# A fused attention, expert and cosine layer: turns of the expert tiles by VectorE, one loop per expert, and x rows in another order of features

**Trace summary.** How to read it: one execution, slowest core, us unless ns; L and a number is a source line. 1 busy time by engine, 2 the same in 40 slices (tenths; PEclk the granted TensorE clock), 3 DMA queues, 4 the chain that set the end, 5 groups by cost and what they waited for, 6 DMA issues and landing times.

```text
span 519.8 us, 10988 instructions
## 1 busy us (share of the span) xinstructions
PE 458.9 (88%) x4241; PEld 363.7 (70%) x4241; DVE 289.8 (56%) x706; ACT 211.7 (41%) x450; POOL 79.5 (15%) x161
## 2 busy tenths in 40 slices
PE   0788999358899969695999999999999999999996
PEld 0566777354567646494778888888888888888884
DVE  2798685500000005564488877576677677665664
ACT  0467657102333423202354444444544544444443
POOL 5455321035142213140000000000000000000000
PEclk9999789568999988987999999999999999999999
DMA  9979879999999689817000000033000002000002
GB/s 220 229 234 242 276 212 361 386 396 365 313 378 404 251 279 380 301 63 243 3 0 0 2 0 2 0 122 121 1 0 2 1 1 81 1 0 0 1 0 82
DMA packets 36143, 77.36 MB, mean 149 GB/s; under 512 B 4416, under 2 KB 15680, under 8 KB 36096
## 3 DMA queue, kind: packets, MB, share of 16 engines
q1 hardware_dynamic: 32800, 69.89, 40.4%
q0 software_dynamic: 1760, 4.98, 3.0%
q10 hardware_dynamic: 1536, 1.84, 1.1%
HBM read 65.95 MB, written 10.75 MB: 148 GB/s over the span
## 4 chain that ended last, share of the span: by engine, by line
PE 49%; DVE 2%; issue 1%; DMA 1%; ACT 1%; POOL 1%; POOLq 0%; ACTq 0%; DVEq 0%
PE bank L1137 16%; PE bank L1138 16%; PE bank L1139 16%; PE bank L1237 1%; DMA y_stage<-y_tokens 1%; DVE reduced L969 1%; DVE reduced L972 1%; POOL y_tokens L547 1%; DMA y_tokens<-y_out,row_of_slot_now 0%; ACT h_copy L691 0%; ACT turns L688 0%; DVE reduced L975 0%; DVE x_tile L946 0%; DVE gT_lo L984 0%; POOL row_of_slot_now L540 0%
## 5 line engine op out<-in xcount | busy, mean ns | idle before, releaser
L1137 PE MATMUL bank<-x2T,win_hi 128*128 128x512 f32 x192 | 76.4, 398 | 1.4 <-DVE x2T L952 1.4
L1137 PE MATMUL bank<-wout_hi,gT_hi 128*128 128x512 f32 x192 | 75.0, 391 | 2.9 <-DVE gT_lo L984 2.9
L1138 PE MATMUL bank<-x2T,win_hi 128*128 128x512 f32 x192 | 75.5, 393 | 0.0
L1139 PE MATMUL bank<-x2T,win_lo 128*128 128x512 f32 x192 | 75.4, 393 | 0.0
L1139 PE MATMUL bank<-wout_hi,gT_lo 128*128 128x512 f32 x192 | 74.8, 389 | 0.0
L1138 PE MATMUL bank<-wout_lo,gT_hi 128*128 128x512 f32 x192 | 74.8, 389 | 0.0
L695 ACT ACTIVATE turns<-reduced,half_pi 128x512 f32<-128x512 f32 x48 | 34.8, 724 | 73.9 <-DVE reduced L975 73.9
L688 ACT ACTIVATE turns<-bank,quarter 128x512 f32<-128x512 f32 x48 | 33.0, 688 | 71.1 <-PE bank L1139 71.1
L914 DVE CAST win_hi<-w_slot 128x1024 fp32r<-128x1024 f32 x8 | 5.5, 692 | 94.7 <-PE bank L1202 94.2
L965 DVE TENSOR_SCALAR turns<-turns 128x512 f32<-128x512 f32 x48 | 20.5, 426 | 60.4 <-ACT turns L688 60.4
L567 ACT ACTIVATE prob<-neg_scores,neg_max 128x120 f32<-128x120 f32 x96 | 30.0, 384 | 38.3 <-DVE neg_max L761 38.3
(11 more groups left out here) (152 smaller groups left out, 683.9 us busy)
## 6 DMA issues: line engine op xcount, KB each, us to landing
w_slot<-weights SPq DMA_DIRECT2D x80, 512.0 KB, 7.1
k_padded<-k_T SPq DMA_DIRECT2D x8, 384.0 KB, 6.1
v_tok<-v_pairs SPq DMA_DIRECT2D x8, 384.0 KB, 8.4
v_window<-v_pairs SPq DMA_DIRECT2D x8, 384.0 KB, 4.6
y_tokens<-zeros SPq DMA_DIRECT2D x6, 512.0 KB, 7.7
x_tile<-x_plain SPq DMA_DIRECT2D x12, 256.0 KB, 4.5
out<-out_stage SPq DMA_DIRECT2D x12, 256.0 KB, 2.1
q<-q_T SPq DMA_DIRECT2D x7, 384.0 KB, 7.3
```

The lines of the kernel that those rows point to most:

```text
L1137: te.matmul(out_ap, a[0], b[0], start=start, stop=False)
L1138: te.matmul(out_ap, a[0], b[1], start=False, stop=False)
L1139: return te.matmul(out_ap, a[1], b[0], start=False, stop=stop)
```

**Starting point.**

| what | before |
|---|---|
| median of 3 runs | 518.84 us (518.22 to 519.07) |
| profiled execution, its own time | 521.56 us |
| its span | 519.8 us |
| TensorE (PE) busy | 458.9 us, 88% |
| VectorE (DVE) busy | 289.8 us, 56% |
| ScalarE (ACT) busy | 211.7 us, 41% |
| GpSimd (POOL) busy | 79.5 us, 15% |
| mean granted TensorE clock | 0.943 |

**Computes.**

```python
# attention over (2, 8, 768, 64): a window of +-15 keys and 24 block summaries per query
k_sum = k.reshape(B, H, nb, 32, D).max(axis=3);  v_sum = v.reshape(B, H, nb, 32, D).mean(axis=3)
a = softmax(concat([masked local scores, q @ k_sum.T * scale + log(32)]))
x = (a @ concat([v, v_sum])) as (1536, 512)

# experts: 8 of them, 512 -> 1024 -> 512, one per token, and tokens with x @ w_skip <= 0 take none
logits = x[do] @ w_gate;  e_idx = argmax(logits);  gate = softmax(logits)[e_idx]
y[mask] = gate[mask, None] * (np.maximum(xc[mask] @ w1[e], 0.0) @ w2[e])
out[do] = x[do] + y

# last layer, 512 -> 2048 -> 512
h = x @ w_in;  g = h * np.cos(h);  return g @ w_out
```

**Change tried.** x rows are kept with each quarter of 128 features holding 32 of every 128; a tile's 32 tokens are gathered as 128 quarters of rows, which lie on 128 partitions, and VectorE transposes them in squares of 32. The hidden rows are made in two halves, each with its own ReLU, VectorE transpose and half of the second product. The weights stay as stored and are read with strides. All tiles of an expert run in one loop, first and second product in the same pass. GpSimd gathers the tile four ahead before it scatters the result of each tile. The transposes of the attention and of the last stage become products of 32 columns with the identity. The splits of w_in and w_out start later and are shared between ScalarE and VectorE. x is stored in 4 transfers instead of 6. The diff, cut:

```diff
-EARLY = 5
-SPLIT = {5: 5, 7: 6, 8: 7}
+WIN_SLOT = 3
+WIN_LOW = {2: 5, 3: 6, 5: 7}
+WOUT_HIGH = {2: 2, 4: 3, 6: 4, 8: 5, 10: 6, 11: 7}
+WOUT_LOW = {4: 2, 6: 3, 8: 4, 10: 5, 11: 6, 13: 7}
...
+        def turned(t, c):
+            return x_tok[:, t, :].rearrange("p (q c i) -> p q c i", q=CG, c=KC)[:, :, c, :]
...
-        xg = at("x_sorted", b, [P, NBLK, DM])
+        xg = at("x_sorted", b, [P, CG, P])
+        x_now = at("x_one_tile", b + 2 * KB, [P, P])
...
+            xq = xd.rearrange("t (q f) -> (t q) f", q=CG)
+            for j in range(CG):
+                pool.indirect_dma_start(xg[:, j, :], None, xq,
+                                        bass.IndirectOffsetOnAxis(ap=gidx[:, 0, j:j + 1].bitcast(U32), axis=0))\
+                    .then_inc(gathered[j], 16)
+            for j in range(2):
+                pool.wait_ge(gathered[j], 16)
+                pool.sem_inc(x_ready, 1)
...
+            def block_of_tiles(k):
                 for j in range(CG):
+                    pool.wait_ge(xt_ready, CG * k + (j + 1))
+                    g.tensor_copy(gidx_now[:, j:j + 1], gidx[:, bass.ds(k + 1, 1), j:j + 1].rearrange("p o q -> p (o q)"))\
+                        .then_inc(gidx_copied, 1)
+                    pool.wait_ge(gidx_copied, CG * k + (j + 1))
+                    pool.sem_inc(gidx_taken, 1)
+                    pool.indirect_dma_start(xg[:, j, :], None, xq,
+                                            bass.IndirectOffsetOnAxis(ap=gidx_now[:, j:j + 1].bitcast(U32), axis=0))\
+                        .then_inc(gathered[j], 16)
+                    pool.wait_ge(gathered[(j + 2) % CG], 16 * (k + (1 if j < 2 else 2)))
+                    pool.sem_inc(x_ready, 1)
                     ge(pool, y_stored[j], 16 * k)
                     g.tensor_copy(idx_now[:, j:j + 1], idx4[:, bass.ds(k, 1), j:j + 1].rearrange("p o q -> p (o q)"))\
                         .then_inc(idx_copied, 1)
                     pool.indirect_dma_start(yd, bass.IndirectOffsetOnAxis(ap=idx_now[:, j:j + 1].bitcast(U32), axis=0),
                                             y_out[:, j, :], None).then_inc(y_stored[j], 16)
-            scatter_block(0)
...
...
+            def relu(n, u):
+                act.wait_ge(h_ready[u], n + 1)
+                sc.activation(hid[u][:, :], h_ps[u][:, 0:P], ACT.Relu).then_inc(relu_done[u], 1)
...
-            copy_hT(0)
+            for u in range(2):
+                relu(0, u)
             with act.Fori(1, ntiles) as n:
-                copy_block(n + 1)
-                relu(n)
-                copy_xT(n + 1)
+                relu(n, 0)
                 copy_y(n)
-                copy_hT(n)
+                relu(n, 1)
...
+            def win_high(c):
+                chunk_wait(act, WIN_SLOT, 1, c)
+                sc.activation(win_hi[:, c, :], wslot[WIN_SLOT][:, c, :], ACT.Copy).then_inc(win_hi_act, 1)
+            def wout_high(c):
+                chunk_wait(act, 0, 2, c)
+                sc.activation(wout_hi[:, c, :], wslot[0][:, c, :], ACT.Copy).then_inc(wout_hi_done, 1)
+            act.wait_ge(expert_done, 7)
+            for c in range(KC, NCH):
+                win_high(c)
...
                 copy_x2(q, 0, q, None)
+            for c in range(2):
+                wout_high(c)
...
+                    if g == 0 and f in WOUT_HIGH:
+                        wout_high(WOUT_HIGH[f])
...
-                f = P * (i % PPB)
-                v.tensor_tensor(x_tok[:, t:t + TPS, f:f + P].rearrange("p t (h d) -> p t h d", h=2),
-                                both[:, :, 1:1 + 2 * D].rearrange("p t (h d) -> p t h d", h=2),
-                                rinv[:, par, :, :].rearrange("p t (h o) -> p t h o", o=1).broadcast_to([P, TPS, 2, D]),
-                                ALU.mult).then_inc(x_done, 1)
+                for u in range(TPS):
+                    last = v.tensor_tensor(turned(t + u, i % PPB).rearrange("p (h e) i -> p h e i", h=2),
+                                           both[:, u, 1:1 + 2 * D].rearrange("p (h e i) -> p h e i", h=2, i=MT),
+                                           rinv[:, par, u, :].rearrange("p (h o n) -> p h o n", o=1, n=1)
+                                           .broadcast_to([P, 2, D // MT, MT]), ALU.mult)
+                last.then_inc(x_done, 1)
...
+            dve.wait_ge(gidx_spread, 1)
+            v.tensor_scalar(gidx[:, 0:NBLK, :], gidx_ps[:, 0:CG * NBLK].rearrange("p (q k) -> p k q", q=CG), float(CG),
+                            group_col[:, :], ALU.mult, ALU.add).then_inc(gidx_ready, 1)
...
+            def take_x(n):
+                dve.wait_ge(x_ready, n + 1)
+                v.tensor_copy(x_now[:, :], xg[:, bass.ds(n % CG, 1), :].rearrange("p o f -> p (o f)")).then_inc(x_taken, 1)
+            def turn_x(n):
+                dve.wait_ge(x_taken, n)
+                v.transpose(xTt[:, :, :].rearrange("p c q -> p (c q)"), x_now[:, :]).then_inc(xt_ready, 1)
+            def turn_hidden(n, u):
+                dve.wait_ge(relu_done[u], n + 1)
+                v.transpose(hT[u][:, :, :].rearrange("p c q -> p (c q)"), hid[u][:, :]).then_inc(ht_ready[u], 1)
+            dve.wait_ge(base_ready, 1)
+            last_tile = dve.value_load(base[0:1, E:E + 1], min_val=E, max_val=MAXT) - 1
+            dve.wait_ge(x_ready, 1)
+            v.transpose(xTt[:, :, :].rearrange("p c q -> p (c q)"), xg[:, 0, :]).then_inc(xt_ready, 1)
+            with dve.Fori(0, last_tile) as n:
+                turn_hidden(n, 0)
+                take_x(n + 1)
+                turn_hidden(n, 1)
+                turn_x(n + 1)
+            turn_hidden(last_tile, 0)
+            turn_hidden(last_tile, 1)
+            dve.sem_inc(xt_ready, CG - 1)
...
             dve.wait_ge(expert_done, 7)
-            for c in range(EARLY):
-                wout_split(c)
+            for c in range(KC):
+                chunk_wait(dve, WIN_SLOT, 1, c)
+                v.tensor_copy(win_hi[:, c, :], wslot[WIN_SLOT][:, c, :]).then_inc(win_hi_done, 1)
+                win_low(c, win_hi_done, c + 1)
...
+            win_low(KC, win_hi_act, 1)
+            for c in range(2):
+                wout_low(c)
...
-                    if g == 0 and f in SPLIT:
-                        wout_split(SPLIT[f])
+                    if g == 0 and f in WIN_LOW:
+                        win_low(WIN_LOW[f], win_hi_act, WIN_LOW[f] - KC + 1)
+                    if g == 0 and f in WOUT_LOW:
+                        wout_low(WOUT_LOW[f])
...
-                f = P * (i % PPB)
                 for u in range(TPS):
-                    last = te.transpose(xt_ps[par][:, P * u:P * (u + 1)], x_tok[:, t + u, f:f + P], ident[:, :])
+                    for q in range(CG):
+                        o = P * q + MT * (i % PPB)
+                        last = te.matmul(xt_ps[par][MT * q:MT * (q + 1), P * u:P * (u + 1)], x_tok[:, t + u, o:o + MT],
+                                         ident[:, :], start=True, stop=True)
...
+            def first_product(n, e, u):
+                if u == 0:
...
                 for c in range(KC):
-                    last = te.transpose(xb_ps[:, P * c:P * (c + 1)], x[:, P * c:P * (c + 1)], ident[:, :])
-                last.then_inc(t1_ready, 1)
-            def first_product(n, e):
-                primed(pe, xt_ready, n + 1)
-                primed(pe, relu_done, n)
+                    cols = w[:, c, :].rearrange("p (m g i) -> p m g i", g=CG, i=MT)
+                    for g in range(CG):
+                        last = te.matmul(h_ps[u][MT * g:MT * (g + 1), 0:P], xTt[:, c, :], cols[:, KC * u:KC * (u + 1), g, :],
+                                         start=(c == 0), stop=(c == KC - 1))
+                last.then_inc(h_ready[u], 1)
...
+                pe.wait_ge(ht_ready[u], n + 1)
+                if u == 0:
+                    primed(pe, y_copied, n)
                 w = wslot[SLOT_OF[e]]
...
-            def second_product(n, e):
...
-                        last = te.matmul(y_ps[MT * g:MT * (g + 1), 0:P], hT[:, k % JC, MT * (k // JC):MT * (k // JC + 1)],
-                                         w[:, KC + k // 2, o:o + P], start=(k == 0), stop=(k == CG * JC - 1))
-                last.then_inc(y_ready, 1)
+                        rows = w[:, KC + (KC * u + c) // 2, DM * (c % 2):DM * (c % 2 + 1)]
+                        last = te.matmul(y_ps[MT * g:MT * (g + 1), 0:P], hT[u][:, c, :],
+                                         rows.rearrange("p (c q i) -> p c q i", c=KC, q=CG)[:, :, g, :],
+                                         start=(u == 0 and c == 0), stop=(u == 1 and c == KC - 1))
+                if u == 1:
+                    last.then_inc(y_ready, 1)
...
-            transpose_block(0)
             for e in range(E):
                 weights_wait(pe, e, 0)
-                tile(first[e], e, e - 1 if e else None)
-                weights_wait(pe, e, 1)
-                with pe.If(first[e] + 1 < first[e + 1]):
```

(112 more changed lines are left out.)

39 lines of the change are left out of this document (5 added, 34 removed).

**Effect.** The edit saved 2.8% of the run time.

The kernel with the change took 503.43 us (median of 4 runs, 502.56 to 505.49) beside 518.53 us (517.68 to 519.07) for the kernel before on the same chip: a ratio of 0.9716, interval 0.9681 to 0.9751, 15.1 us less. The forecast was 513 us.

A forecast was written before the change was run, and what follows sets the result against it. The prediction took TensorE to limit the expert stage before the change; it summed 18 saved there + 3 for the first tile - 4 - 5 - 4 - 2 given back = 6 us off, so 513 us, range 502 to 521.

The forecast's parts named there:

- A tile would take 4.5 us: Expert stage: two GpSimd pairs of index copy and scatter or gather take 4.1 us, with waits 4.5 us a tile.
- the tile term: Expert stage: 18 tiles at 4.5 us are 81 us, where they took TensorE 85 us at 4.7 us each.
- Stalls and half clock: Expert stage, where TensorE jumps between experts' code: about 10 us of stalls and cold start left, stage 91 us instead of 109.
- The way through ScalarE and VectorE: Each expert tile: the way by ScalarE and VectorE is hidden behind the other half product, about 0.98 us.
- The first tile would start 3 us earlier: Start of the expert stage: one small gather awaited instead of four block gathers issued 1.25 us apart, saving 3 us.
- the attention would lose 4 us: Attention stage: VectorE's division of a step split into two instructions loses some 4 us over 24 steps.
- The two padded tiles: Behind the last expert tile: each padded tile needs a gather too, 4 us on the chain to the last stage.
- The turns by 16 products: Turns by 16 small products cost about 0.4 us more for each of 12 tiles, 5 us.
- the splits moved to the last stage: Last stage: splits of weights moved there delay its first slots by 2 us.
- the givebacks: Outside the expert stage: padded tiles, turns, attention and splits, less the earlier first tile, 12 us net given back.

**Why the prediction was wrong.**

The kernel became 15.1 us faster and not 6, because the expert stage shrank from 108.9 to 81.8 us and not to 91. The main cause is TensorE's shorter tile together with its fewer pauses: from tile to tile it took 3.76 us instead of 4.70, 16.9 us over 18 tiles, and the rest of the stage (pauses, half clock, first and last tile, expert ends) fell from 24.3 to 14.1 us, 10.2 us. A kernel between the two shows what each is worth when the other is there: the changed kernel with six idle transposes in each tile put back on TensorE. The view of busy time by stretch, cut at tenths of a us, has TensorE's sum first.

The kernel before:

```profile
116.40:225.40 109.00, 94.37 (x1851) 64.13 (x1851) 19.50 (x22) 33.54 (x89) 31.30 (x44) 0.92 0.89 326
```

The changed kernel with the transposes put back as a load:

```profile
114.60:207.80 93.20, 88.66 (x2426) 75.16 (x2426) 20.08 (x74) 13.38 (x53) 41.99 (x71) 0.98 0.93 348
```

The changed kernel:

```profile
117.60:199.50 81.90, 72.70 (x2321) 64.81 (x2320) 21.93 (x75) 13.54 (x53) 43.08 (x70) 1.00 1.00 376
```

**Fewer pauses and a fuller clock: 15.8 us (109.0 to 93.2) at the same TensorE load.** Steps of 4.73 us in the second kernel against 4.70 in the first show that the load is the same. Idle time of TensorE fell from 14.6 to 4.5 us, and its busy time from 94.4 to 88.7 us with the granted clock, 0.92 and 0.98: after a pause of 4.35 us, for instance, the next product had taken 3.64 us instead of 1.93. What this rests on is the one loop for each expert. With the written-out tile and the jumped-over loop put back alone, the changed kernel took 528.3 us for 503.4, with four pauses of 4.0 to 4.8 us, each at such a jump and each with an instruction packet landing 1.4 to 1.6 us before its end; with a jump over 320 instructions that never run it took 532.3 us. But the 15.8 us aren't the loop's alone. In the kernel before, two pauses stood at jumped-over loops, 5.9 us, and the half clock behind the longer one cost 2.5: 8.4 us. The rest is 1.9 us less in pauses inside products, 2.2 us of waits for ScalarE that are gone, and products that ran at half clock for reasons of their own: the first one of the stage, behind a wait for the gather (3.47 us for 1.93), and the last one, behind a wait for ScalarE (3.64 for 1.96). And given one loop for each expert alone, the kernel before lost all its pauses without a releaser (12.3 us) and gained nothing, 520.8 us for 520.9, because the second product then waited 0.87 us in every tile for ScalarE. The loop pays only where the tile's own chain is hidden, here behind the other half's products.

**The turns taken off TensorE: 11.3 us (93.2 to 81.9).** TensorE's busy time fell by 16.0 us and 4.7 us of it came back as idle time, since the pauses grew when the tiles got shorter. In kernel time, putting them back cost 9.6 us.

So the turns are worth 11 to 17 us of the stage and the pauses and the clock 10 to 16, by the order in which they are taken. The turns taken off the kernel before alone weren't tried.

Point by point:

- *A tile would take 4.5 us, since GpSimd gathers and scatters in 4.1 and waits besides. This is the step that failed.* It took 3.76 us in the expert with five tiles and 4.06 in the one with six, so the tile term was 18 x 0.2 = 3.6 us in the forecast, and by the steps it was 18 x 0.94 = 16.9 (11.3 by the turns put back). GpSimd's 4.1 us were right (4.07 measured). But its time isn't the step's: four tiles of x and four of y lie between it and TensorE, 18 tiles are few, and TensorE's pauses let it catch up. Only in the third expert, after 7 tiles, did TensorE come down to GpSimd's pace. GpSimd's waits beyond its 4.07 us were for the results of TensorE's tiles, 10.4 us in five of them: time in which it was ahead, not time that TensorE waited.
- *Stalls and half clock would fall from 24 to about 10 us.* After the change the stage is 18 x 3.76 = 67.7 us and 14.1 more. About 9.5 of them are pauses and the slower first tile, where 10 were forecast; the rest is GpSimd's hold on the long expert (1.3) and the short matmul at each expert's end (0.47, seven times). The size was right, the place half: the jump from one expert's code to the next accounts for 5.9 of the 12.3 us of pauses before, and these went. The other 6.4 us stood inside second products and stayed, as 6.7 us. Each ends 1.4 to 1.5 us after an instruction packet has landed, with no jump near it. So the stage came out 9.2 us under the forecast 91: 13.3 less for the tiles (67.7 for 81), 4.1 more for the rest (14.1 for 10).
- *The way through ScalarE and VectorE is hidden behind the other half product.* Right: 0.62 us from ReLU to the turned half, under 0.98 us of products.
- *The first tile would start 3 us earlier, and the attention would lose 4 us.* The attention's last product for the logits ended at 98.7 us for 93.4, 5.3 lost: VectorE writes x in two instructions of 0.29 us instead of one of 0.42, TensorE turns it in 16 matrix instructions instead of 2, and one pause of 1 us fell there. From there to the first product of the experts it was 4.1 us less, where 3 were forecast, and about half of it is the forecast's: from the first gather to that product it took 7.0 us instead of 8.9. The other 2.3 us came before the gather: in the kernel before it waited for a store of x that stood behind weight loads in SyncE's queue and was issued at 101.6 us, so that it started at 107.6, when the indices were ready at 102.1; after, the last stores go out from ScalarE's queue and nothing waits for them. More would have gained nothing: the first turned x was there at 116.4 us, and TensorE was busy with its 24 idle transposes until 117.7. Together 1.2 us later, 1 us as forecast; that the loss and the gain were both larger than forecast and cancelled is luck.
- *The two padded tiles would cost 4 us.* The gap in front of the last stage grew by 5.6 us, 20.3 to 25.9, and 4.8 of it went away when the gathers behind the fourth tile were left out. Right, and somewhat more, as GpSimd was still behind when the last tile ended.
- *The turns by 16 products would cost 5 us over 12 tiles, and the splits moved to the last stage 2 us.* The last stage is 4.2 us longer. Each of its 8 turns beside the products costs 1.01 us to the next product instead of 0.35 and starts 0.09 us later, 6.0 us in all, and 1.7 us were won back in the first 12 products, which ran at full clock (2.65 us for 4.35). The splits cost nothing: TensorE's waits for VectorE in that stage are as before, 4.3 us on the two lines of the page (1.4 and 2.9).

All in all the givebacks were forecast as 12 us net and measured as 11 (1.2 + 5.6 + 4.2). The miss is the tile term: 13.3 us less than forecast, against 4.1 us more in the rest of the stage.

**What to carry to other kernels.**

An engine that runs a few buffers ahead or behind doesn't set the step of the one it serves until the buffers are used up; take its time for a step against the number of steps and slots, and don't add to it the waits in which it is itself ahead. Where an engine pauses with no releaser, look whether an instruction packet lands shortly before the pause ends: code that is jumped over cost here 25 to 29 us in loops of 3.8 us, and the cure was a single loop. It gained nothing by itself where it meant giving up work held one tile behind; the tile's chain had to be hidden in another way first. Pauses inside a product show the same packets, and in the changed kernel the single loop left them where they were. Count the change of TensorE's clock in with the pauses, since behind a pause of 4 us the next product lasted 1.7 us longer.

**What the runs showed of the hardware.**

- A jump of TensorE over 320 instructions that never run cost 28.9 us in one kernel, in pauses of up to 6.2 us; the long ones stood behind single-tile experts. Behind the experts with more tiles the same jump was free at its place. The Trainium skill, "Runtime: NRT & Kernel Launch", section "Instruction fetch mechanics", says that kernels prefer full unrolling where possible because of such stalls; no run here was fully unrolled, and with an expert's first tile written out and its loop jumped over the kernel was slower (528.3 us) than with the loop alone (503.4).
- In all eight kernels every pause of TensorE without a releaser in the expert stage, if longer than 0.31 us, ended 1.2 to 1.9 us after a packet of instructions had landed, inside products as well as at jumps.
- The pauses fall while weights keep the DMA engines busy (93.5% for the weights' queue in the one shown, 82 to 93% in the other three at the written-out tiles). In the changed kernel's last stage 11 instruction packets arrive with that queue at 5.7%, and TensorE has no pause without a releaser there; its products also follow each other more slowly there, every 0.23 us instead of 0.03. Whether an idle DMA would shorten the pauses in the expert stage wasn't tried.
- Putting the turns and the jumps back together cost 40.4 us, 6 more than the two alone. In the expert stage they add up (37.0 us for 11.3 + 25.1), so the 6 us arise outside it; where wasn't settled.
